# Attention scores as S transposed, in two column halves of the TensorE array

**Profiler page.** How to read it: one execution, slowest core, us unless ns; L and a number is a source line. 1 busy time by engine, 2 the same in 40 slices (tenths; PEclk the granted TensorE clock), 3 DMA queues, 4 the chain that set the end, 5 groups by cost and what they waited for, 6 DMA issues and landing times.

```text
span 1429.3 us, 23629 instructions
## 1 busy us (share of the span) xinstructions
PE 1395.9 (98%) x6821; PEld 1151.7 (81%) x6822; DVE 621.6 (43%) x1313; ACT 547.0 (38%) x908; POOL 206.2 (14%) x322
## 2 busy tenths in 40 slices
PE   8999999999999999999999999689999999999997
PEld 7778887887887887887887889678888878888886
DVE  3554445444535444444543446863212263313521
ACT  3544534434434435335345344233212263222521
POOL 1110000000000000000000000333223354324432
PEclk7899999999999999999999999699999999999999
DMA  5231000000101001001000000452111154212211
GB/s 165 90 91 29 32 16 16 30 16 16 35 10 45 15 1 45 16 0 45 15 0 30 1 30 1 162 192 104 37 44 44 39 207 159 97 42 98 95 39 39
DMA packets 66835, 78.11 MB, mean 55 GB/s; under 512 B 44624, under 2 KB 44656, under 8 KB 66672
## 3 DMA queue, kind: packets, MB, share of 16 engines
q1 hardware_dynamic: 51744, 40.39, 9.0%
q0 software_dynamic: 9984, 28.34, 5.9%
q10 hardware_dynamic: 5072, 8.93, 1.7%
HBM read 59.81 MB, written 18.89 MB: 55 GB/s over the span
## 4 chain that ended last, share of the span: by engine, by line
PE 93%; DVE 3%; ACT 1%; issue 1%; DMA 1%; ACTq 0%; POOL 0%; SPq 0%; DVEq 0%; POOLq 0%
PE PS L598 26%; PE PS L582 26%; PE PS L695 15%; PE PS L721 14%; PE PS L706 2%; PE PS L560 2%; PE PS L545 2%; PE PS L520 1%; PE PS L677 1%; PE PS L538 1%; DVE sel_b L1257 1%; PE PS L567 1%; PE PS L554 1%; PE PS L550 0%; DMA s_raw<-in_state_dram 0%
## 5 line engine op out<-in xcount | busy, mean ns | idle before, releaser
L1062 DVE TENSOR_TENSOR g_lo<-relu_g,g_hi 128x512 fp32r<-128x512 f32 (+1 forms) x144 | 95.4, 663 | 400.2 <-ACT g_hi L824 400.0
L811 ACT ACTIVATE relu_g<-PS 128x512 f32<-128x512 f32 (+1 forms) x144 | 82.6, 574 | 415.8 <-PE PS L582 402.1
L598 PE MATMUL PS<-wout_hi,g_hi 128*128 128x512 f32 x544 | 224.1, 412 | 2.0 <-DVE g_lo L1062 1.8
L582 PE MATMUL PS<-xt_hi,win_hi 128*128 128x512 f32 (+1 forms) x576 | 219.0, 380 | 0.0
L582 PE MATMUL PS<-xt_hi,win_lo 128*128 128x512 f32 (+1 forms) x576 | 218.4, 379 | 0.0
L582 PE MATMUL PS<-xt_lo,win_hi 128*128 128x512 f32 (+1 forms) x576 | 218.1, 379 | 0.0
L598 PE MATMUL PS<-wout_hi,g_lo 128*128 128x512 f32 x544 | 213.2, 392 | 0.0
L598 PE MATMUL PS<-wout_lo,g_hi 128*128 128x512 f32 x544 | 212.1, 390 | 0.0
L1070 DVE CUSTOM_DVE_ANT_0 junk<-y_sb,emb 128x512 bf16<-128x512 f32 x256 | 176.0, 687 | 6.3 <-DVE logit_blk L1070 2.0
L695 PE MATMUL PS<-we_hi,xg_hi 128*128 (+1 forms) x312 | 127.0, 407 | 1.8 <-DVE xg_lo L1306 1.4
L598 PEld LDWEIGHTS PS<-wout_hi,g_hi 128*128 128x128 f32 x544 | 102.3, 188 | 30.9 <-issue 10.6
(11 more groups left out here) (218 smaller groups left out, 1890.9 us busy)
## 6 DMA issues: line engine op xcount, KB each, us to landing
we_raw<-in_moe_w_dram SPq DMA_DIRECT2D x28, 1024.0 KB, 5.5
moe_rows<-y_sb ACTq DMA_DIRECT2D x32, 256.0 KB, 2.2
x_tok<-in_x_dram SPq DMA_DIRECT2D x60, 128.0 KB, 2.6
y_sb<-in_moe_w_in_dram POOLq DMA_DIRECT2D x8, 512.0 KB, 3.8
y_sb<-in_moe_w_out_dram POOLq DMA_DIRECT2D x8, 512.0 KB, 3.7
emb<-in_moe_expert_emb_dram SPq DMA_DIRECT2D x1, 2048.0 KB, 8.0
x_g<-moe_rows,gather_idx POOLq DMA_INDIRECT x42, 3.6
gate_g<-gates,gather_idx POOLq DMA_INDIRECT x40, 2.4
```

The lines of the kernel that those rows point to most:

```text
L582: last = nc.tensor.matmul(PS[:, f % 2, 0:n], w[:, c, f * P:(f + 1) * P], v[:, c, 0:n], start=(m == 0), stop=(m == 3 * CD - 1))
L598: last = nc.tensor.matmul(PS[:, YB + t, :], v[:, f % 2, t * P:(t + 1) * P], w[:, f, :], start=(f == 0 and m == 0), stop=(f == CF1 - 1 and ...
L811: nc.scalar.activation(relu_t[:, 0:n], PS[:, f % 2, 0:n], ACT.Relu).then_inc(relu_done, 1)
L1062: nc.vector.tensor_tensor(g_lo[:, f % 2, 0:n], g_full[:, 0:n], g_hi[:, f % 2, 0:n].bitcast(F32), ALU.subtract).then_inc(glo_done, 1)
```

**Old kernel.**

| what | value |
|---|---|
| time, median of 3 runs | 1430.88 us (1428.9 to 1431.16) |
| profiled execution's own time | 1431.04 us |
| its span | 1429.3 us |
| TensorE matmuls busy | 1395.9 us (98%) |
| TensorE weight loads busy | 1151.7 us (81%) |
| VectorE busy | 621.6 us (43%) |
| ScalarE busy | 547.0 us (38%) |
| chain that ended last | TensorE 93%, VectorE 3%, ScalarE 1% |

**Reference program.**

```python
B, H, S, Ns, D = (8, 8, 512, 32, 64)
scale = 1.0 / np.sqrt(D)
scores = scale * np.matmul(x, state.transpose(0, 1, 3, 2))    # tokens x states
a = softmax(scores)                 # over the 32 states (max, exp, sum + 1e-9)
xread = np.matmul(a, state)
scores2 = scale * np.matmul(state, x.transpose(0, 1, 3, 2))   # states x tokens
a2 = softmax(scores2)               # over the 512 tokens
sread = np.matmul(a2, x)
out = np.concatenate([xread, sread], axis=2)
...
h = x @ w_in                        # 4608 x 512 x 2048
g = np.maximum(h, 0.0) ** 2
y = g @ w_out
...
# each row is then routed to one of 8 experts (512 x 1024 x 512) and scaled by its gate
```

**Modification.**

- Job 3 computes the scores with states on the partitions and tokens along the row: two matmuls with 64 weight columns and 512 streamed columns, one for each half of the array's columns. Before, eight matmuls with 128 weight columns and 64 streamed ones gave tokens on the partitions.
- The roles of the two softmaxes are swapped. The one over tokens (`greatest`, the exponent into `wide`) now starts from job 3's copy in SBUF, and the one over states (`shift`, `exp_attn`, `by_state`) from job 4's transposed scores in PSUM. The exponent over states and `by_state` move from job 4 to job 5.
- Job 6 (state reads) works on one head at a time: 16 matmuls with 64 weight columns and 32 streamed ones, on alternating column halves, in place of 8 with 128 and 64. ScalarE copies the result in one instruction in place of four.

```diff
@@ -236,7 +236,7 @@
         sbd_ready = sem("sbd_ready")
         job_done = sem("job_done")
         evac = [sem("evac0"), sem("evac1")]
-        shifted, exp_done, nb2_ready = sem("shifted"), sem("exp_done"), sem("nb2_ready")
+        exp2_done, exp_done, nb2_ready = sem("exp2_done"), sem("exp_done"), sem("nb2_ready")
         a_ready, a2_ready, xhi_done = sem("a_ready"), sem("a2_ready"), sem("xhi_done")
         unit_seq = sem("unit_seq")
         ld_s1, job_done1, unit_seq1 = sem("ld_s1"), sem("job_done1"), sem("unit_seq1")
@@ -539,11 +539,10 @@
                                                        x_tok_of(a, g)[:, 2 * (s - 1) + t, j * P:(j + 1) * P], ident[:, :])
                 elif s == 3:
                     pe.wait_ge(L.evac[0], evacs(a, k - 1))
-                    for t in range(TT):
-                        for j in range(2):
-                            at = t * P + j * PAIR
-                            last = nc.tensor.matmul(bank[:, at:at + PAIR], L.x_head[:, j, t * P:(t + 1) * P],
-                                                    L.s_blk_t[:, j, j * PAIR:(j + 1) * PAIR], start=True, stop=True)
+                    for j in range(2):
+                        states = slice(j * PAIR, (j + 1) * PAIR)
+                        last = nc.tensor.matmul(bank[states, :], L.s_blk_t[:, j, states], L.x_head[:, j, :],
+                                                start=True, stop=True)
                 elif s == 4:
                     pe.wait_ge(L.evac[1], evacs(a, k - 1))
                     for t in range(TT):
@@ -557,10 +556,12 @@
                     pe.wait_ge(L.evac[1], evacs(a, k - 1))
                     for j in range(2):
                         for t in range(TT):
-                            last = nc.tensor.matmul(bank[:, j * PAIR:(j + 1) * PAIR],
-                                                    x_tok_of(a, g)[:, t, j * P:(j + 1) * P],
-                                                    L.score[:, t, j * PAIR:(j + 1) * PAIR],
-                                                    start=(t == 0), stop=(t == TT - 1))
+                            for q in range(2):
+                                h = 2 * j + q
+                                last = nc.tensor.matmul(bank[q * D:(q + 1) * D, j * NS:(j + 1) * NS],
+                                                        x_tok_of(a, g)[:, t, h * D:(h + 1) * D],
+                                                        L.score[:, t, h * NS:(h + 1) * NS],
+                                                        start=(t == 0), stop=(t == TT - 1))
                 else:
                     pe.wait_ge(a_ready, u + 1)
                     for t in range(TT):
@@ -780,25 +781,31 @@
                     dst = L.x_head[:, :, (s - 1) * 2 * P:s * 2 * P].rearrange("p j (t q) -> p t j q", t=2)
                     nc.scalar.activation(dst, bank.rearrange("p (t j q) -> p t j q", t=2, j=2),
                                          ACT.Copy).then_inc(L.evac[k % 2], 1)
-                elif s in (3, 5):
+                elif s == 3:
                     act.wait_ge(L.job_done, jobs(a, k))
                     nc.scalar.activation(L.score[:, :, :].rearrange("p t q -> p (t q)"), bank,
                                          ACT.Copy).then_inc(L.evac[k % 2], 1)
-                elif s == 4:
+                    act.wait_ge(L.evac[k % 2], evacs(a, k))
                     act.wait_ge(nb2_ready, u + 1)
-                    nc.scalar.activation(wide[:, g, :], bank, ACT.Exp, bias=L.nb2[:, 0:1], scale=SCALE,
-                                         accum_out=L.sm2[:, 0:1]).then_inc(L.evac[k % 2], 1)
-                    act.wait_ge(shifted, u + 1)
-                    nc.scalar.activation(L.attn, L.attn, ACT.Exp, scale=SCALE).then_inc(exp_done, 1)
+                    nc.scalar.activation(wide[:, g, :], L.score[:, :, :].rearrange("p t q -> p (t q)"), ACT.Exp,
+                                         bias=L.nb2[:, 0:1], scale=SCALE, accum_out=L.sm2[:, 0:1]
+                                         ).then_inc(exp2_done, 1)
+                elif s == 5:
+                    exp_attn(a, k)
+                    act.wait_ge(L.job_done, jobs(a, k))
+                    nc.scalar.activation(L.score[:, :, :].rearrange("p t q -> p (t q)"), bank,
+                                         ACT.Copy).then_inc(L.evac[k % 2], 1)
                 elif s == 6:
                     act.wait_ge(L.job_done, jobs(a, k))
-                    for j in range(2):
-                        for q in range(2):
-                            col = j * PAIR + q * NS
-                            last = nc.scalar.activation(
-                                sread[q * D:(q + 1) * D, 2 * g + j, bass.ds(a * NS, NS)],
-                                bank[q * D:(q + 1) * D, col:col + NS], ACT.Copy)
-                    last.then_inc(L.evac[k % 2], 1)
+                    nc.scalar.activation(sread[:, 2 * g:2 * g + 2, bass.ds(a * NS, NS)],
+                                         bank[:, 0:PAIR].rearrange("p (j n) -> p j n", j=2),
+                                         ACT.Copy).then_inc(L.evac[k % 2], 1)
+
+            def exp_attn(a, k):
+
+                L = lane(a, k)
+                act.wait_ge(L.evac[0], evacs(a, k - 1))
+                nc.scalar.activation(L.attn, L.attn, ACT.Exp, scale=SCALE).then_inc(exp_done, 1)
 
             def squared_relu(b, f, n, post):
                 i = b * CF1 + f
@@ -994,16 +1001,11 @@
                     nc.vector.tensor_copy(L.s_blk_t[:, :, :].rearrange("p j q -> p (j q)"),
                                           bank[:, 0:2 * P]).then_inc(L.evac[0], 1)
                 elif s == 3:
-                    seq = Chain(dve, L.unit_seq, chained(a, k))
-                    dve.wait_ge(L.evac[1], evacs(a, k))
-                    sc = L.score[:, :, :].rearrange("p t (h n) -> p (t h) n", n=NS)
-                    seq.link(nc.vector.tensor_reduce(L.mx[:, :], sc, AX, ALU.max))
-                    nc.vector.tensor_tensor(L.attn.rearrange("p t (h n) -> p (t h) n", n=NS), sc,
-                                            L.mx[:, :].rearrange("p (c n) -> p c n", n=1).broadcast_to([P, TT * UH, NS]),
-                                            ALU.subtract).then_inc(shifted, 1)
+                    greatest(a, k)
                 elif s == 4:
-                    greatest(a, k)
                     by_token(a, k)
+                    shift(a, k)
+                elif s == 5:
                     by_state(a, k)
                 elif s == 7:
                     dve.wait_ge(L.job_done, jobs(a, k))
@@ -1012,21 +1014,33 @@
             def greatest(a, k):
 
                 L = lane(a, k)
-                seq = Chain(dve, L.unit_seq, chained(a, k) + 1)
-                dve.wait_ge(L.job_done, jobs(a, k))
-                seq.link(nc.vector.tensor_reduce(L.mx2[:, :], PS[:, L.bank + k % 2, :], AX, ALU.max))
+                seq = Chain(dve, L.unit_seq, chained(a, k))
+                dve.wait_ge(L.evac[1], evacs(a, k))
+                seq.link(nc.vector.tensor_reduce(L.mx2[:, :], L.score[:, :, :].rearrange("p t q -> p (t q)"), AX,
+                                                 ALU.max))
                 nc.vector.tensor_scalar(L.nb2[:, :], L.mx2[:, :], -SCALE, None, ALU.mult).then_inc(nb2_ready, 1)
 
             def by_token(a, k):
 
                 L = lane(a, k)
                 g = k // UJOBS
-                seq = Chain(dve, L.unit_seq, chained(a, k) + 2)
-                dve.wait_ge(L.evac[0], evacs(a, k))
+                seq = Chain(dve, L.unit_seq, chained(a, k) + 1)
+                dve.wait_ge(exp2_done, a * UNITS + g + 1)
                 seq.link(nc.vector.tensor_scalar(L.sm2[:, 1:2], L.sm2[:, 0:1], 1e-9, None, ALU.add))
                 seq.link(nc.vector.reciprocal(L.sm2[:, 2:3], L.sm2[:, 1:2]))
                 nc.vector.tensor_scalar(wide[:, g, :], wide[:, g, :], L.sm2[:, 2:3], None,
                                         ALU.mult).then_inc(a2_ready, 1)
+
+            def shift(a, k):
+
+                L = lane(a, k)
+                seq = Chain(dve, L.unit_seq, chained(a, k) + 3)
+                dve.wait_ge(L.job_done, jobs(a, k))
+                sc = PS[:, L.bank + k % 2, :].rearrange("p (c n) -> p c n", n=NS)
+                seq.link(nc.vector.tensor_reduce(L.mx[:, :], sc, AX, ALU.max))
+                nc.vector.tensor_tensor(L.attn.rearrange("p t (h n) -> p (t h) n", n=NS), sc,
+                                        L.mx[:, :].rearrange("p (c n) -> p c n", n=1).broadcast_to([P, TT * UH, NS]),
+                                        ALU.subtract).then_inc(L.evac[0], 1)
 
             def by_state(a, k):
 
@@ -1164,7 +1178,7 @@
                 if k % UJOBS != 4 or k >= UNITS * UJOBS:
                     job(0, k)
                 elif k > UJOBS:
-                    for step in (greatest, by_token, by_state):
+                    for step in (by_token, shift):
                         for g in range(UNITS):
```

**Forecast.** TensorE was taken as the bound in the seven attention blocks. Scores 10 us and start 2 us saved, reads nothing, 2 us left for the half form; it predicted 1419 us, 1405 to 1433 us in 8 cases of 10.

**Effect.** Change in run time: -1.4%.

The changed kernel takes 1406.68 us (median of 4 runs, 1405.79 to 1406.78) against 1429.89 us for the kernel before, run beside it (4 runs, 1427.16 to 1431.16): a ratio of 0.9855, 95% interval 0.983 to 0.988. The span of the profiled execution went from 1429.3 to 1405.0 us.

What follows compares the result with a forecast made beforehand.

Steps and rivals of the forecast that it cites:

- 10 us for the scores: Scores job: four passes of 512 columns take 1.0 to 1.1 us, some 0.65 us less, in sixteen units.
- 2 for the start: Before the loop: states' softmax no longer waits for the scores' transposes; some 4 us shrink, 2 us kept.
- 2 for the half form: Matmuls on half of the columns: 2 us left for what going in and out of that form may cost.
- the wrong branch: Reads job: load time goes with its columns, 53 ns a pass, job stays at 1.7 us, nothing won.
- the other case: Reads job: alternating halves hide one another's load, job falls to about 1.1 us, another 10 us go.
- The other side: Reads job: half load costs full 106 ns, job 3.4 us, kernel about 1446 us; slower by over 0.2%: chance 0.17.

**Why the prediction was right, though partly for wrong reasons.**

- **Main cause.** The kernel got faster because the scores and the state reads now run on two 64-column halves of the TensorE array that work at the same time. In the trace the passes of both jobs start in pairs, one on each half, 6 to 7 ns apart. The passes alone give nothing: one of 512 columns takes 0.48 us on a half, 0.43 us at the full width; a short one takes 58 ns in place of 108, but the reads need 32 of them in place of 16. With both jobs put back to the full width, and the scores' new form and the swapped softmaxes kept, the kernel took 1425.95 us against 1426.94 us before (ratio 0.9997, 0.9981 to 1.0012) and a unit of attention 47.03 us against 47.10 us. With the half forms it takes 45.94 us: 1.16 us less than before in each of 14 units, 16.2 of the 23.2 us measured.
- **The time: near the edge.** I forecast 1419 us, 1405 to 1433, and 1406.68 us was measured, 1.7 us inside. My terms, 10 us for the scores and 2 for the start less 2 for the half form, add up to 10 us, which from 1430.88 us gives 1421; the forecast takes off 12. That it fell inside the range is in part luck: the reads' gain was left out, the scores' came for another reason, and the start gave more.
- **Bound: right.** I said that TensorE bounds the loop and that a job is worth its TensorE time. TensorE is at 98% after as before, and its matmul time fell by 25.9 us, the span by 24.3 us.
- **Scores: the size right, by luck.** I forecast 1.0 to 1.1 us for the job and it takes 1.01 us; a unit gains 0.50 us by it (46.44 us with full-width scores, 45.94 us on halves), 7 us in 14 units. But I counted on no overlap of the halves and on cheap streaming, 0.265 us for 512 columns. On full-width weights four such passes took 1.72 us, 0.43 us each, as long as the 16 short passes before. My figure came from a row of before in which two jobs stand together, one with its operands on rows 0 to 63 of the array and one on rows 64 to 127. The trace of before already showed that they overlap:

```profile
139.81 0.70 PE L520 MATMUL PS<-wide,s_blk 64*128 64x512 f32 x2
```

Two passes start 7 ns apart, and the other two only at 140.34 us, 0.53 us later. I had divided a time in which two parts of the array ran at once. The Trainium skill says it in "TensorEngine Tiling (Array Packing)", section Tiling Modes: "Different tiles can execute LdWeights and Matmul in parallel". The trace agrees for column halves: starts 6 ns apart, and 1.01 us against 1.72 us.

- **Reads: the wrong branch taken.** I took 53 ns a pass and a job of 1.7 us as likeliest, nothing won, and 1.1 us, one half hiding the other's load, only as the other case. The price of a pass was nearly right, 58 ns, but two run at a time, so the job takes 1.06 us; with the old reads put back into the changed kernel it took 1414.32 us and a unit was 0.59 us longer, 8.3 us in 14 units. This is the larger part of what the 12 us lacked. With the reads of one half behind one another, eight at a time, half of the overlap was lost and the job took 1.36 us.
- **The other side: its premise was false.** I priced a half load at the full 106 ns, 3.4 us for the job and 1446 us in all. 32 passes on full loads do take 3.49 us (1463.58 us in one run); a pass on a half load takes 58 ns, and it runs beside another.
- **Going in and out of the half form: too small.** I left 2 us, since no row of before had jobs on half of the columns. The 12 matmuls behind a half-form job take 2.95 us against 2.82 us behind the same jobs before; 0.13 us for 28 jobs is 3.6 us (0.18 us a job against the full-width scores). A hint stood in the trace of before: behind the jobs on half of the rows the 12 matmuls took 2.96 us. The Trainium skill, "TensorEngine Tiling (Array Packing)", section Tiling Modes, says that changing the tiling mode drains TensorE. The trace fits that: 0.09 us more in front of the job and 0.11 us more behind it.
- **Start: mis-sized, and its cause is open.** I kept 2 us; in the profiled pair the first layer starts 6.8 us earlier (35.16 against 41.99 us), while TensorE's granted clock was at the low level for some 20 us before and for 3 to 4 us after. I expected the swapped order to do this; alone it did not (first layer at 40.33 us). The kernel before itself spreads from 1421.77 to 1431.14 us over the 28 runs beside the experiments, and its time goes with the mean clock: 1421.8 to 1423.4 us at 0.99, 1428.2 to 1431.1 us at 0.981 to 0.984. The changed kernel's four runs stood at 0.986 to 0.988; at these clocks six runs of the kernel before took 1423.48 to 1426.94 us, so that 17 to 21 us are the change's at equal clock, and the rest of the 23.2 us is where the low clock fell. Whether the change also keeps the clock up is not settled, but not chance alone either, it seems: with the swapped order and at least one of the two half forms none of 16 runs was below 0.986, with the order alone 7 of 12 were, with the new reads alone 6 of 8, and before 12 of 28.

**What to carry to other kernels.**

Matmuls of a saturated TensorE that need at most 64 weight columns can be sent alternately to the two column halves. Short f32 ones, paced by their weight loads, and long ones, paced by their streams, gained here for the same reason: two ran at once. Eight in a row on one half gave up half of the reads' gain. Swapping the stationary and the streamed operand was worth nothing by itself, since one form waited for loads (1.73 us) as long as the other for streams (1.72 us). Before dividing the time of a row by its passes, look in narrow windows at when each pass starts, and at which part of the array it uses.

**What the runs showed of the hardware that was not expected.**

- An f32 pass of 512 columns over the whole width takes 0.43 us (1.72 us by 4), while the f32r passes of the layers come 0.23 us apart (154.74, 154.97, 155.20 us in the run with full-width scores). On a half of the columns a pass takes 0.48 us, but two run at once, and four finish in 1.01 us.
- Short f32 passes behind 128-column loads start every 108 to 112 ns whether they stream 64 or 32 columns; behind 64-column loads every 58 to 59 ns on one half, with 32 columns streamed, and on both halves at once when the order lets them. The Trainium skill, "TensorE: Matmul & The Clock Gate", section LDWEIGHTS (loading the stationary operand), gives the load as columns by 1.2, in ns: an estimate of 107 ns for 128 columns and of 53 ns for 64. The traces agree to within 6 ns, on the longer side.
- TensorE did not keep the program's order between the halves: with eight passes of one half ahead of eight of the other, the spacing of the starts shows the first of the other half 6 ns after the fifth of the eight.
- The time of the unchanged kernel moves by up to 9 us with the mean granted clock, 0.981 to 0.99. In the profiled run of before the low level came right after waits of 1.31 and 0.56 us of TensorE between 23 and 26 us; in the changed kernel TensorE waited 1.59 and 1.40 us between 19 and 27 us and stayed at the full clock until past 35 us.
